# Running product of a three-stage kernel: the place of ScalarE's table load for the square root

### What does this kernel compute?

```python
mag = np.sqrt(a_re * a_re + a_im * a_im)
scale = np.minimum(mag, 0.999) / (mag + 1e-06)
a_re_n, a_im_n = (a_re * scale, a_im * scale)
for t in range(S):
    new_re = ar * S_re - ai * S_im          # ar, ai: a_re_n, a_im_n at step t
    new_im = ar * S_im + ai * S_re
    S_re, S_im = (new_re + kv, new_im)      # kv: outer product of k[t] and v[t]
    y[:, :, t] = np.einsum('bhd,bhde->bhe', q[:, :, t], S_re)
x = _moe_ref(x=y_as_rows, **moe_kwargs)
return _moe2_ref(x=x, **moe2_kwargs)
```

### What does the change do?

The request for the square root's table stands in front of `roots(g + 2)` in every iteration that has one, behind `spread_out(g - 1)`. Before, it was asked for by hand only in iteration 0; in the others the build put the load directly ahead of the root's own instruction, behind the waits of `roots`.

```diff
                 if g > 0:
                     spread_out(g - 1)
+                if g + 2 < GROUPS:
+                    act.preload_act_table_set("sqrt_and_others")
                 if g == 0:
-                    act.preload_act_table_set("sqrt_and_others")
                     act.wait_ge(emb_step, 2)
                     act.activation(embn[:, 2:3], embn[:, 1:2], ACT.Sqrt).then_inc(emb_step, 1)
                 if g + 2 < GROUPS:
```

### What did one profiled run look like?

The page is one execution under the profiler, slowest core; times in us unless marked ns, Lnnn a source line. Parts: engine busy times, 40 slices in busy tenths (PEclk is TensorE's granted clock), DMA queues, the critical chain, the costliest instruction groups (busy, mean ns, idle before and its releaser), DMA issues.

```text
span 805.4 us, 17899 instructions
## 1 busy us (share of the span) xinstructions
PE 670.8 (83%) x6792; PEld 628.7 (78%) x6792; DVE 655.9 (81%) x1241; ACT 480.0 (60%) x673; POOL 214.4 (27%) x183
## 2 busy tenths in 40 slices
PE   0525252099999999949999999999999999999997
PEld 0313131088888888839999999999999999999997
DVE  7999999999999999967869657756898696676672
ACT  7698888567766766453666555545644544544541
POOL 3200000011111111004343466632344322233422
PEclk9865655589999999968999999999999999999999
DMA  7221311018933323456766565667655765765640
GB/s 192 70 62 44 89 44 30 0 51 147 174 119 107 117 88 107 147 104 218 247 222 196 203 202 196 225 195 245 211 200 187 253 211 187 238 212 190 239 148 30
DMA packets 78342, 123.77 MB, mean 154 GB/s; under 512 B 12986, under 2 KB 60582, under 8 KB 78096
## 3 DMA queue, kind: packets, MB, share of 16 engines
q1 hardware_dynamic: 71120, 106.43, 43.8%
q0 software_dynamic: 7168, 16.64, 5.8%
HBM read 111.30 MB, written 13.75 MB: 155 GB/s over the span
## 4 chain that ended last, share of the span: by engine, by line
PE 50%; DVE 4%; DMA 1%; issue 1%; ACT 0%; POOL 0%; POOLq 0%; SPq 0%; DVEq 0%
PE banks L1281 22%; PE banks L1343 15%; PE banks L1326 8%; PE banks L1256 2%; PE banks L1266 1%; DMA raw<-w1b 1%; DVE mix_spot L1548 1%; DVE w_lo L899 1%; PE banks L1263 1%; DMA xbuf<-mix_y,to_scatter 0%; PE banks L1248 0%; DVE mix_hT_lo L1647 0%; PE banks L1238 0%; DVE mix_y L1671 0%; DVE mix_entry L1573 0%
## 5 line engine op out<-in xcount | busy, mean ns | idle before, releaser
L1281 PE MATMUL banks<-mix_xT_hi,w_hi 128*128 128x240 f32 x576 | 159.6, 277 | 0.6 <-DVE mix_xT_lo L1656 0.6
L1281 PE MATMUL banks<-mix_xT_lo,w_hi 128*128 128x240 f32 x576 | 158.7, 276 | 0.0
L1281 PE MATMUL banks<-mix_xT_hi,w_lo 128*128 128x240 f32 x576 | 158.1, 274 | 0.0
L1382 ACT ACTIVATE mix_hT_hi<-banks 128x480 fp32r<-128x480 f32 x96 | 54.8, 571 | 111.5 <-PE banks L1281 109.2
L709 PE MATMUL banks<-sq,ident 128*128 128x288 f32 x104 | 48.0, 643 | 81.0 <-ACT sq L626 81.0
L1281 PEld LDWEIGHTS banks<-mix_xT_hi,w_hi 128*128 128x128 f32 x576 | 108.9, 189 | 0.9 <-issue 0.8
L1281 PEld LDWEIGHTS banks<-mix_xT_hi,w_lo 128*128 128x128 f32 x576 | 109.1, 189 | 0.0
L1281 PEld LDWEIGHTS banks<-mix_xT_lo,w_hi 128*128 128x128 f32 x576 | 109.0, 189 | 0.0
L1647 DVE SCALAR_TENSOR_TENSOR mix_hT_lo<-banks,mix_hT_hi 128x480 fp32r<-128x480 f32 x96 | 62.7, 653 | 55.8 <-ACT mix_hT_hi L1382 55.7
L709 PEld LDWEIGHTS banks<-sq,ident 128*128 128x128 f32 x104 | 31.8, 317 | 95.9 <-ACT sq L626 62.0
L1343 PE MATMUL banks<-w_hi,mix_hT_hi 128*128 128x384 f32 (+1 forms) x256 | 89.7, 350 | 1.2 <-DVE mix_hT_lo L1647 1.2
(11 more groups left out here) (236 smaller groups left out, 1696.6 us busy)
## 6 DMA issues: line engine op xcount, KB each, us to landing
raw<-w1b SPq DMA_DIRECT2D x16, 1536.0 KB, 7.7
raw<-w2b SPq DMA_DIRECT2D x16, 1536.0 KB, 6.9
raw<-w1a SPq DMA_DIRECT2D x8, 1536.0 KB, 7.6
raw<-w2a SPq DMA_DIRECT2D x8, 1536.0 KB, 7.8
ring<-a SPq DMA_DIRECT2D x9, 864.0 KB, 5.0
qk<-q SPq DMA_DIRECT2D x48, 96.0 KB, 2.3
qk<-k SPq DMA_DIRECT2D x48, 96.0 KB, 2.3
vt<-v SPq DMA_DIRECT2D x24, 192.0 KB, 2.5
```

The lines of the kernel that those rows point to most:

```text
L1281: last = pe.matmul(pU[g % TURNS][:, n * N:(n + 1) * N], w1p[m][:, b, c, f * P:(f + 1) * P], xT[s][:, c, 0:N], start=(c == 0 and (s, m) == ...
L1382: act.activation(hT[0][:, 2 * g:2 * g + 2, 0:N], pU[g % TURNS][:, 0:2 * N].rearrange("p (c t) -> p c t", c=2), ACT.Relu).then_inc(ph.h_hi, 1)
```

### What were the times without the change?

| what | value |
|---|---|
| median of three runs | 809.02 us (807.45 to 809.7) |
| the profiled execution's own time | 807.12 us |
| its span | 805.4 us |
| PE busy | 670.8 us (83%) |
| DVE busy | 655.9 us (81%) |
| ACT busy | 480.0 us (60%) |
| POOL busy | 214.4 us (27%) |
| L777 cross products, DVE | 65.7 us, x254 |
| L709 sums of squares, PE | 48.0 us, x104 |

### What happened to the run time?

The kernel needs nearly the same time, 0.3% less.

Over 22 executions of each kernel the changed one took 805.04 us (804.19 to 808.85) and the one before 807.54 us (805.95 to 809.88). The ratio is 0.997, 95% interval 0.996 to 0.998: faster by about 2.5 us, between 1.6 and 3.2 us. The kernel before was itself 1.5 us quicker in this comparison than in the three executions that the forecast started from (809.02 us), which are among the 22.

The account below looks back on a forecast made before the run. VectorE was taken to bound the running products, the first 161 us, with later stages only starting earlier: 809.02 - 1.9 = 807.1 us, range 805.4 to 808.7; within 0.3% had chance 0.69, faster 0.27.

Parts of the forecast that it names:

- The mechanism: Running products, first 161 us: VectorE sets the pace and collects only its own 1.9 us wait on ScalarE at group 5.
- an idle time of 2.04 us: ScalarE's wait for TensorE before the square root: it holds the 1.28 us load whole, shortening each round from group 3 on.
- 12.3 against 13.6 us: After group 5, ScalarE's rounds of about 12.3 us are shorter than VectorE's 13.6 us, so no further wait to win.
- 71.1: ScalarE's negation of group 5 should end near 71.1 us, ahead of the 72.1 at which VectorE wants it.
- about 0.1 us of small waits: Running products, VectorE: claimed to go together with the whole 1.9 us wait at group 5.
- The way to a slower end: Earlier copies and sums slow VectorE's SBUF operands 0.3 us in nine groups, expert stage worse: about 811.5 us; slower, chance 0.04.

### Where the prediction held and where it missed

**The mechanism held.** The forecast said that VectorE sets the pace of the running products and that the change wins only what VectorE waits for ScalarE ahead of group 5. The main cause of the measured 2.5 us is just that: VectorE's waits for ScalarE's chain of rounds, 1.90 us for the negated plane of group 5 and 0.48 us at the reciprocals of groups 3 to 5, which the table load of 1.28 us per round made late. With the load moved in the four rounds up to that wait alone, the kernel was 3.1 us faster (1.9 to 4.2); with it moved in the five rounds behind alone, it took 808.17 us against 808.16. TensorE's mean granted clock over a whole execution is a little higher after the change (0.921 to 0.931, against 0.918 to 0.925 before), but it is 0.925 to 0.929 with the five later loads moved, too, and nothing was gained there. Two further runs agree by their profiles and not by their times. With one load moved, that of the root of group 6, and with no load moved but the negations put ahead of the reciprocals, the running products ended 1.69 and 1.44 us earlier than in a profile of the unchanged kernel with sums of the same length. The kernels took 807.78 and 808.22 us against 808.16, which leaves out the 1.3 and 1.5 us that the mechanism asks for. In the second the stages behind took 2 us longer in its profile, where the first expert stage began at a granted clock of 0.52 instead of 1.00; whether the timed executions did the same, and why the first shows nothing, stays open.

**The load fits into the idle time where it counts.** The forecast put 1.28 us into an idle time of 2.04 us. Of that time 1.64 us was the wait for TensorE's sums of squares, which ended at 67.16 (61.55 + 5.61); the automatic load started 0.40 us behind them. Measured at group 6 after the change, the load ends with 0.69 us to spare, and the root starts 0.10 us behind the sums instead of 1.69 us. At group 4 it was 0.09 instead of 1.38 us, which is the 1.28 us of the forecast. From group 7 on the load no longer fits whole. At group 7 the sums took only 4.68 us and ended at 76.90, the load at 77.49. At group 8 ScalarE's copies waited 0.50 us for VectorE and started at 85.23, the load ended at 90.66, and the sums at 90.00 (84.78 + 5.22). It costs nothing, since VectorE does not wait there. The Trainium skill, "ScalarE: Activation LUTs", section "What ACT_TABLE_LOAD costs", gives about 1283 ns for the load and about 1380 ns more for a drain at every switch of set. The rows agree with the first number (1.28 us) and show nothing of the second: in the kernel before, a root behind an automatic load starts 1.29 us after the load's start (67.56 and 68.85), and a load directly behind that root starts 0.02 us after its end (69.83 and 69.85).

**No wait came later.** The forecast had ScalarE's rounds shorter than VectorE's, 12.3 against 13.6 us, and no further gain or loss. The round of ScalarE that ends with the negation of group 5 took 12.63 us (57.91 to 70.54), and in each of the following ones ScalarE waits for VectorE, at least 0.50 us at a time. The negation of group 5 ended at 70.64 us, where the forecast had 71.1, and VectorE wanted it at 71.58. In both profiles of the changed kernel no wait of VectorE on ScalarE is left behind the start, and the stages behind took 644.07 us in one and 645.0 us in the other, against 643.98 and 644.5 us in the two of the kernel before.

**The sum of the waits was mis-sized.** The forecast took 1.9 us and "about 0.1 us of small waits" from one profile, and subtracted 1.9. The small waits were 0.48 us in that very profile, so the whole was 2.38 us. The step that failed was this term. It took VectorE's round of 13.6 us as one without a wait, but from group 4 to group 5 the kernel before had 13.65 us per round, and without waits it is 13.53 us (58.05 to 71.58 in the kernel after). The 0.1 us in each round was waiting, and the view of waits did not name it. Beyond that, the waits differ between executions: by the end of the running products, 2.4 us in one profile of the kernel before and 3.2 us in another. One profile gave the low one.

**The starting point was high.** Of the 2.06 us between the forecast of 807.1 and the measured 805.04, 1.48 us lie in the kernel before, whose median over three executions was 809.02 and over 22 was 807.54. A forecast of 1.9 us less from there is 805.6 us. The remaining 0.6 us is of the size of the mis-sized term, though the measured gain, 1.6 to 3.2 us, does not tell 1.9 from 2.4 us. The range, 805.4 to 808.7 us, left too little room below for a median that three executions had set, and so ended 0.4 us above the measured time.

**The way to a slower end did not come.** The forecast's rival was that earlier copies and sums would slow VectorE. One cross product took 298 ns before and after, and VectorE's busy time was 655.9 us before and 655.6 after. The 811.5 us that it was given are also not the sum of its terms: nine times 0.3 us on top of 807.1 are 809.8 us, and no row has a price for the rest.

### What carries over to other kernels?

An automatic table load stands directly ahead of its function, behind that function's waits; here it started 0.08 us, once 0.40 us, after the wait was over. Where ScalarE idles on such a wait, asking for the table in front of it hides the load, and no instruction is added. What that is worth is the pacing engine's waits on ScalarE's chain and nothing more: here four moved loads gave all of it and five gave nothing. Gains of 1.4 and 1.7 us that two other kernels, with one load moved and with earlier negations, had at the end of the running products did not show in their whole times. To size it, hold the pacing engine's round against a round that surely has no wait, as waits of 0.1 to 0.2 us in each round did not show in the view of waits here, and take the kernel's starting time from more than three executions when the effect is a quarter per cent.

### What was not expected of the hardware?

The same twelve matrix instructions, with the same code ahead of them, took 4.78, 5.32, 5.27, 5.34 and 6.10 us in five executions. The granted clock reads 1.00 from 22 to 28.3 us, both in the execution with 4.78 us and in that with 6.10 us, so that row doesn't tell them apart. The waits at the reciprocal of group 3 follow: in the kernel with the loads moved only in the rounds of groups 7 to 11 it is 1.46 us, in the one with a single load moved 0.63 us, a difference of 0.83 us, as between sums of 6.10 and 5.27 us. The Trainium skill, "TensorE: Matmul & The Clock Gate", part "The HAM clock gate", says that the number and the duration of the slow matmuls at the start of a kernel vary from run to run. The traces agree in that the time of this first burst varies by 1.3 us; that the clock is what varies in it is not shown by the granted clock.

For the later groups it is. The same twelve instructions took 4.59 us in a stretch with a granted clock of 0.69, 5.13 at 0.61, 5.61 at 0.56, 5.88 at 0.53 and 6.13 at 0.50, which is the lower of the two levels (1.2 GHz) throughout. So the time of the sums, and with it VectorE's waits in the kernel before, goes with TensorE's clock. The 6.10 us of group 3 are close to the time at the lower level, so the 1.00 that stands beside them is doubtful; no run settles it.

A slow first group of sums does not make the waits longer by itself. The kernel with 6.10 us at group 3 had the smaller sum of waits, 1.91 against 2.38 us, because its next three took 4.66, 5.13 and 5.37 us instead of 5.61 each. Over the three profiles in which ScalarE's order is unchanged in these rounds, the negation that VectorE waits for ended 30.09 us after the start of the first sums plus the time of all four: what counts is the total.
